# Keeping the sums of w1 in DRAM, and moving low parts between VectorE and GpSimd, in an attention and two-MoE kernel

### Which function is being tuned?

```python
kv = einsum('bhsd,bhse->bhde', k, v)              # batch 4, 8 heads, seq 576, head_dim 64
o = einsum('bhsd,bhde->bhse', q, kv)
o = o / sqrt(mean(o * o, -1) + 1e-6) * g_norm      # -> x: 2304 tokens x 512
h = x @ w_in                                       # 512 x 2048
x = (maximum(h, 0) + alpha * minimum(h, 0)) @ w_out
P = exp(x @ w_gate - max)                          # 8 experts
for _ in range(8):
    P /= P.sum(1, keepdims=True) + 1e-9
    P /= P.sum(0, keepdims=True) + 1e-9
    P *= N / E
for e in range(8):                                 # w1[e]: 512 x 1024, w2[e]: 1024 x 512
    out += P[:, e:e+1] * (maximum(x @ w1[e], 0) @ w2[e])
```

### What does the change do?

- T1 to T4 of w1, high and low parts, are stored in DRAM (`w1c`) by the caching pair and loaded by the units of the two later pairs (two transfers of 512 KB a unit). These units no longer make them, and their load of w1 leaves out the 128 KB that only the sums used.
- In the later pairs GpSimd makes the low parts of all four gated sums (M5, M6, M3, M7 in this order); VectorE made those of M5 and M7 before.
- In the caching pair the sums of w2 stand on VectorE behind C22's low part, and ScalarE's copy of them behind that of M5.
- The splits of S4 and A22 for the last stage are made 5 and 4 units before the end of the stage ahead, in place of its last unit, and their high parts lie in a free part of `x_parts`.
- GpSimd's low part of w1 in the later pairs waits for all products of two units before, not for M7 of the unit before.

```diff
 ...
         def high(s, i):
+            if s == STAGES - 1 and i in (S4, A22):
+                return x_parts[:, KH + (i == A22), 0:2 * BLK].rearrange("p (k c) -> p k c", k=KH)
             return slot(ring_parts, s, HIGH_AT[i])
 ...
         def low(s, i):
 ...
         LATE_SUMS_AT = {14: (S1,), 13: (S2,), 12: (S3,), 11: (S4,)}
-        LATE_SPLITS_AT = {10: (A11,), 9: (A12,), 8: (S2,), 7: (S1,), 6: (S3,), 0: (S4, A22)}
+        LATE_SPLITS_AT = {10: (A11,), 9: (A12,), 8: (S2,), 7: (S1,), 6: (S3,), 5: (S4,), 4: (A22,)}
 ...
                 for i in range(2):
-                    sp.dma_start(raw1[:, u % 2, KT * i:KT * (i + 1), :], first[i].rearrange("(k p) c -> p k c", p=P))\
-                        .then_inc(raw1_in[u % 2], 16)
+                    k = KH if u >= FIRST_S and i == 0 else 0
+                    sp.dma_start(raw1[:, u % 2, KT * i + k:KT * (i + 1), :],
+                                 first[i].rearrange("(k p) c -> p k c", p=P)[:, k:, :]).then_inc(raw1_in[u % 2], 16)
+
+            def store_first_sums(u):
+
+                ch, b = u - MLP_UNITS, u % 2
+                sp.wait_ge(t_lo, u + 1)
+                for h, t in enumerate((w1h, w1l)):
+                    sp.dma_start(w1c[ch, :, h, :, :], t[:, b, T1:, :].bitcast(F32)).then_inc(w1_out[b], 16)
+
+            def load_first_sums(u):
+
+                ch, b = chunk(u) % STAGE_UNITS, u % 2
+                sp.wait_ge(w1_out[b], 32 * (ch // 2 + 1))
+                if u < FIRST_S + 2:
+                    sp.wait_ge(w1_out[b], 32 * (STAGE_UNITS // 2))
+                sp.wait_ge(m_done, PRODUCTS * (u - 1))
+                for h, t in enumerate((w1h, w1l)):
+                    sp.dma_start(t[:, b, T1:, :].bitcast(F32), w1c[ch, :, h, :, :]).then_inc(w1_in[b], 16)
             def load_second(u):
 ...
                         load_first(u + 2)
+                    if caches(u):
+                        store_first_sums(u)
+                    if u == FIRST_S - 1:
+                        load_first_sums(u + 1)
                     if caches(u - 1):
 ...
                     load_first(u + 2)
+                    load_first_sums(u + 1)
                     for f in range(4):
 ...
                         load_first(u + 2)
+                    if u + 1 < UNITS:
+                        load_first_sums(u + 1)
                     if u < UNITS and n % CHUNKS == 1 and CHUNKS <= n < CHUNKS * (2 * EXPERTS - 1):
 ...
                 pool.wait_ge(b_hi, u + 1)
-                if u >= 1:
+                if u >= FIRST_S:
+                    pool.wait_ge(m_done, PRODUCTS * (u - 1))
+                elif u >= 1:
                     pool.wait_ge(m_done, PRODUCTS * (u - 1) + M7 + 1)
 ...
                                         ALU.subtract).then_inc(b_lo, 1)
+                if u >= FIRST_S:
+                    return
                 pool.wait_ge(t_hi, u + 1)
 ...
             for u in range(FIRST_S):
-                differences(u + 1)
+                if u + 1 < FIRST_S:
+                    differences(u + 1)
                 if caches(u - 1):
 ...
                 if u > FIRST_S:
+                    sum_low(u - 1, M5, s1r[:, :], 1)
                     sum_low(u - 1, M6, s2r[:, :], 2)
                     sum_low(u - 1, M3, graws[:, AT2[M3], 1, :], 3)
-                if u + 1 < UNITS:
-                    differences(u + 1)
+                    sum_low(u - 1, M7, graws[:, AT2[M7], 1, :], 4)
                 if u == FIRST_S:
 ...
             def sums_high(u):
                 sc.wait_ge(t_ready, 4 * u + 4)
+                if caches(u - 2):
+                    sc.wait_ge(w1_out[u % 2], 32 * ((u - 2 - MLP_UNITS) // 2 + 1))
                 nc.scalar.activation(w1h[:, u % 2, T1:, :].rearrange("p m c -> p (m c)"),
 ...
                 if makes:
-                    if u + 1 < UNITS:
-                        sums_high(u + 1)
                     if len(splits) > 1:
 ...
                 take_gT(u, 3)
-                if caches(u - 1):
-                    weight_sums_high(u - 1)
                 take_x2(u, 2)
 ...
                     rest_high(u - 1, C22)
-                if 1 <= u < UNITS - 1:
+                if 1 <= u < FIRST_S - 1:
                     sums_high(u + 1)
 ...
                 nc.scalar.activation(m5s[:, :], side_bank(u), ACT.Copy).then_inc(snap, 1)
+                if caches(u - 1):
+                    weight_sums_high(u - 1)
                 take_x2(u, 3)
 ...
                     dve.wait_ge(t2_out, 32 * STAGE_UNITS)
+                else:
+                    dve.wait_ge(s_lo, 4 * (v - 1) + 1)
                 nc.vector.tensor_tensor(s1r[:, :], c21[:, :], c22[:, :], ALU.add).then_inc(ssum, 1)
 ...
                 if v >= 1:
-                    dve.wait_ge(s_lo, 2 * (v - 1) + 1)
+                    dve.wait_ge(s_lo, 4 * (v - 1) + 2)
                 nc.vector.tensor_tensor(s2r[:, :], s1r[:, :], g11r[:, :], ALU.subtract).then_inc(ssum, 1)
 ...
                     .then_inc(ssum, 1)
-
-            def sum_low(u, m, src, n):
-
-                k = AT2[m]
-                dve.wait_ge(s_hi, 4 * chunk(u) + n)
-                nc.vector.tensor_tensor(gparts[:, k, 1, :], src, gparts[:, k, 0, :].bitcast(F32), ALU.subtract)\
-                    .then_inc(s13_lo, 1)
 ...
                 if not uses:
+                    take_rest(w, C22)
                     weight_sums(w)
-                    take_rest(w, C22)
                     take_sum(u, 0)
 ...
                         finish_block(w, M2, C11)
-                    sum_low(w, M5, s1r[:, :], 1)
                     evict(w, M6)
-                    sum_low(w, M7, graws[:, AT2[M7], 1, :], 4)
                 for i in LATE_SUMS_AT.get(made, ()):
 ...
                     side_split(u, C11)
-                    if caches(u - 1):
-                        weight_sums(u - 1)
                     if u == 0:
 ...
                     take_rest(u - 1, C22)
+                if caches(u - 1):
+                    weight_sums(u - 1)
                 take_sum(u, 0)
 ...
                 elif i == M6:
-                    pe.wait_ge(t_lo, u + 1)
+                    if u < FIRST_S:
+                        pe.wait_ge(t_lo, u + 1)
+                    else:
+                        pe.wait_ge(w1_in[u % 2], 32 * (chunk(u) // 2 + 1))
                     pe.wait_ge(snap, 3 * u + 1)
 ...
                     pe.wait_ge(g_lo, 3 * v + {M1: 1, M2: 2, M4: 3}[m])
-                elif m in (M6, M3):
-                    pe.wait_ge(s_lo, 2 * v + (1 if m == M6 else 2))
-                else:
-                    pe.wait_ge(s13_lo, 2 * v + (1 if m == M5 else 2))
+                else:
+                    pe.wait_ge(s_lo, 4 * v + {M5: 1, M6: 2, M3: 3, M7: 4}[m])
                 for d in range(2):
 ...
         args.append(nc.dram_tensor(f"in_{name}", a.shape, mybir.dt.from_np(a.dtype), kind="ExternalInput").ap())
+    w1c = nc.dram_tensor("w1c", (EXPERTS * CHUNKS, P, 2, 4, KW), F32, kind="Internal").ap()
     w2c = nc.dram_tensor("w2c", (EXPERTS * CHUNKS, P, PRODUCTS, 2, DH2), F32, kind="Internal").ap()
 ...
     out = nc.dram_tensor("out", (N, D), F32, kind="ExternalOutput").ap()
-    moe_program(nc, *args, w2c, gt, out)
+    moe_program(nc, *args, w1c, w2c, gt, out)
     result = run_bass_kernel_spmd(nc, [arrays], core_ids=[0])
     return result.results[0]["out"]
```

More of the change, by code:

```diff
@@ L69, with moe_program @@
 FACTOR_OF = {M1: 0, M2: 1, M3: 2, M5: 3, M7: 4, M4: 5, M6: 6}
-def moe_program(nc, q, k, v, g_norm, w_in, w_out, alpha, w_gate, w1, w2, w2c, gt, out):
+def moe_program(nc, q, k, v, g_norm, w_in, w_out, alpha, w_gate, w1, w2, w1c, w2c, gt, out):
     ctx = ExitStack()
@@ L247, in moe_program @@
         t2_out = sem("t2_out")
+        w1_out = [sem(f"w1_out{i}") for i in range(2)]
+        w1_in = [sem(f"w1_in{i}") for i in range(2)]
         w2_in = [sem(f"w2_in{i}") for i in range(PRODUCTS)]
@@ L255, in moe_program @@
         s_lo = sem("s_lo")
-        s13_lo = sem("s13_lo")
         b_done = sem("b_done")
```

### What did one profiled run look like?

One profiled execution on the slowest core, in us unless ns is written; L12 is line 12 of the kernel. 1 busy time (PEld: TensorE's weight loads), 2 busy tenths in 40 slices (PEclk: granted clock), 3 DMA queues, 4 the chain that ended last, 5 costly groups with the idle time before them and its releaser, 6 DMA issues. The chain is left out here.

```text
span 1989.9 us, 30668 instructions
## 1 busy us (share of the span) xinstructions
PE 1935.2 (97%) x10836; PEld 1797.2 (90%) x10836; DVE 1464.1 (74%) x2313; ACT 892.9 (45%) x1564; POOL 1507.9 (76%) x1156
## 2 busy tenths in 40 slices
PE   8899999999999999999999999999989999999997
PEld 7889898888888888888899999999989999999996
DVE  4655556554666554566689989999898898998996
ACT  5644444444444444444444444444444444444442
POOL 2766566555767777777789899899987989989983
PEclk9999999999999999999999999999999999999998
DMA  9422222122555555555665655555555566565553
GB/s 242 120 75 65 64 66 73 58 70 91 178 163 175 184 190 176 178 182 179 192 186 166 172 154 166 164 164 157 163 146 173 162 174 159 160 176 164 162 159 96
DMA packets 295639, 295.73 MB, mean 149 GB/s; under 512 B 18080, under 2 KB 223040, under 8 KB 295488
## 3 DMA queue, kind: packets, MB, share of 16 engines
q1 hardware_dynamic: 294768, 293.74, 50.3%
q10 hardware_dynamic: 720, 0.03, 0.0%
HBM read 230.19 MB, written 63.51 MB: 148 GB/s over the span
## 5 line engine op out<-in xcount | busy, mean ns | idle before, releaser
L1587 PE MATMUL ps<-ring_parts,w1h 128*128 128x384 f32 x1680 | 572.8, 341 | 6.1 <-DVE hh L1119 2.8
L1590 PE MATMUL ps<-ring_parts,w1l 128*128 128x384 f32 x1680 | 563.8, 336 | 0.0
L1291 DVE TENSOR_TENSOR eacc<-ps,eacc 128x384 f32<-128x384 f32 x500 | 310.8, 646 | 73.3 <-PE ps L1655 73.3
L657 POOL TENSOR_TENSOR w1l<-raw,w1h 128x768 fp32r<-128x768 f32 x120 | 225.6, 1880 | 180.0 <-PE ps L1590 178.8
L1587 PEld LDWEIGHTS ps<-ring_parts,w1h 128*128 128x128 f32 x1680 | 316.2, 188 | 34.8 <-DVE g11r L1235 12.0
L1589 PE MATMUL ps<-x_parts,w1h 128*128 128x384 f32 x960 | 322.9, 336 | 0.0
L1653 PE MATMUL ps<-gparts,w2f 128*128 128x384 f32 x896 | 305.5, 341 | 15.4 <-DVE eacc L1291 9.6
L1590 PEld LDWEIGHTS ps<-ring_parts,w1l 128*128 128x128 f32 x1680 | 316.2, 188 | 0.0
L661 POOL TENSOR_TENSOR w1l<-tt,w1h 128x1024 fp32r<-128x1024 f32 x120 | 311.5, 2596 | 0.1
L1655 PE MATMUL ps<-gparts,w2f 128*128 128x384 f32 x896 | 300.4, 335 | 0.0
L1654 PE MATMUL ps<-gparts,w2f 128*128 128x384 f32 x896 | 300.4, 335 | 0.0
(11 more groups left out here) (151 smaller groups left out, 3641.3 us busy)
## 6 DMA issues: line engine op xcount, KB each, us to landing
w2f<-w2c SPq DMA_DIRECT2D x448, 256.0 KB, 2.8
raw<-in_moe_w SPq DMA_DIRECT2D x256, 256.0 KB, 3.5
w2c<-w2p SPq DMA_DIRECT2D x96, 256.0 KB, 2.7
w2c<-t2h SPq DMA_DIRECT2D x32, 512.0 KB, 2.9
w2c<-raw_parts SPq DMA_DIRECT2D x32, 512.0 KB, 2.9
raw<-in_moe_w_in SPq DMA_DIRECT2D x48, 256.0 KB, 3.1
raw<-in_moe_w_out SPq DMA_DIRECT2D x48, 256.0 KB, 2.8
x<-gt SPq DMA_DIRECT2D x16, 384.0 KB, 8.7
```

The lines of the kernel that those rows point to most:

```text
L657: nc.gpsimd.tensor_tensor(w1l[:, u % 2, B22:T1, :].rearrange("p m c -> p (m c)"), r[:, KW:4 * KW], w1h[:, u % 2, B22:T1, :].rearrange("p m ...
L1291: nc.vector.tensor_tensor(dst, src, dst, ALU.add).then_inc(e_taken, 1)
L1587: nc.tensor.matmul(bank, wh, xh, start=i in (M1, M2, M5) and kt == 0, stop=False, skip_group_check=True)
L1590: last = nc.tensor.matmul(bank, wl, xh, start=False, stop=kt == KH - 1, skip_group_check=True)
```

### How long did it take before?

| | |
|---|---|
| time, median of 3 runs | 1988.55 us (1987.55 to 1992.14) |
| the profiled execution | 1991.72 us, its span 1989.9 us |
| TensorE (PE) busy | 1935.2 us, 97% |
| VectorE (DVE) busy | 1464.1 us, 74% |
| GpSimd (POOL) busy | 1507.9 us, 76% |
| ScalarE (ACT) busy | 892.9 us, 45% |
| DMA | 295.73 MB, mean 149 GB/s |

### What was expected?

The prediction took TensorE to bound the kernel: 1988.55 - 9 (idle time near the next factors) - 1 (caching pair) + 1 (start of late units and tail) = 1979.5 us, range 1969 to 1988.

### What happened to the run time?

New time over old: 1.0038, so close to no change.

The changed kernel takes 1995.71 us (median of 6 runs, 1994.10 to 1997.57) against 1987.92 us before (6 runs, 1985.41 to 1992.14): ratio 1.0038, 95% interval 1.0025 to 1.0051. It is slower by 7.8 us, 0.4%. The profiled execution took 1994.1 us, its span 1992.3 us. The profiled one of before was among its slower ones, so the two spans differ by 2.4 us only; what follows is read per stretch and per unit.

What follows compares the result with a forecast made beforehand.

Steps and rivals of the forecast that it cites:

- M5's low part fits into the 1.05 us: GpSimd, later pairs: M5's low part fills its 1.05 us idle wait for ScalarE, so M6's low part comes no later.
- where TensorE is busy for 100.00 of 100 us nothing can be won: Full stretches of the last two pairs: 565 matmuls per 100 us at 100.00 us busy, so no gain there.
- The 1.95 us taken off VectorE: Each of 64 units: low parts of M5 and M7, 0.907 and 1.040 us, leave VectorE for GpSimd.
- The 9 us to be won in 1200 to 1500 us: Where VectorE also makes the next stage's factors: 9 of TensorE's 12.9 us idle time taken back.
- The caching pair may win 1 us from the later sums of w2: Caching pair: making w2's sums later may win 1 us.
- The load of DMA: Later pairs: loads grow some 60 GB/s on 163, DMA share from near 0.6 to an estimated 0.8, still hidden.
- The strongest way to the other side: TensorE waits 0.2 us in each of 64 units, caching pair waits for its stores: 1993 us; slower given 0.10.

### Why was the prediction wrong?

A gain of 9 us was forecast (1979.5 us, at most 1988) and the kernel became 7.8 us slower, 1995.71 us.

- **Main cause: the order of two low parts on GpSimd, which the prediction took as free.** GpSimd makes the low part of the factor of product M5 ahead of that of M6 in each of 64 units. The prediction argued that M5's low part fits into the 1.05 us in which GpSimd was idle ahead of M6's, so that M6's would come no later. TensorE indeed never had to wait for it in the full stretches. What was missed is what VectorE did in that idle time: its third gated sum (`g12r - s2r`, both in SBUF) ran in 0.56 us because GpSimd was idle, and took 1.26 us once GpSimd worked beside it. That step lies in the ring of VectorE and TensorE that sets the length of a unit, and lengthened it from 14.56 to 15.1 us. With M6's low part put first and nothing else changed, the sum was back at 0.56 us and the kernel took 1959.45 us, 36.3 us less. With M7's low part back on VectorE, and M5's still first on GpSimd, it took 1998.50 us.
- **The prediction held that where TensorE is busy for 100.00 of 100 us nothing can be won. That was wrong, and with it the unspoken premise that VectorE sets no limit there.** Before, 565 matmuls per 100 us were 14.9 us a unit, set by a ring: VectorE from M7's eviction to g11r (10.90 us), then TensorE from product M5 to the second-layer M7 (4.0 us). TensorE comes to M5 only when g11r, VectorE's gating of block C11, is there. The busy time hid it, since a matmul's end is modelled. The weight loads told it, with 3.4 us of waits for g11r in 19 units of 1600 to 1900 us. At 12 matmuls in 2.08 us, 84 take 14.56 us; with the short ring 579 fitted.
- **The 1.95 us taken off VectorE (the low parts of M5 and M7) stood outside this ring**, just ahead of VectorE's wait for M7, which grew from 1.32 to 3.16 us. With both low parts back on VectorE the kernel took 1964.93 us and a full stretch still held 579 matmuls. They count only while the next factors are made: there this kernel had 560 matmuls per 100 us, against 578 with them on GpSimd and M6's first.
- **The 9 us to be won in 1200 to 1500 us, where VectorE also makes the next factors, were nearly right**: TensorE's idle time fell from 12.9 to 5.5 us, 7.5 us won even with the long ring.
- **"The caching pair may win 1 us from the later sums of w2" had the wrong sign.** With these sums back at their old places the kernel took 1985.33 us, 10.4 us less. About 5 us are lost while VectorE also works the gates (546 matmuls against 572 in 500 to 620 us), and 4 to 5 at the end of the pair. There VectorE's first gated sum waits 3.3 us for the store of the last sums, then its first eviction 2.6 us for the stores of the output, which stand behind it in the queue, and TensorE 4.3 us for that eviction. How much of the loss each of these waits makes was not tried apart. VectorE's own time in 620 to 980 us did fall, from 203 to 151 us, and TensorE held 1761 matmuls against 1753: almost nothing to win there.
- **The load of DMA was estimated well and hides**: a busy share of 0.8 was forecast, 0.71 to 0.75 measured at 215 to 239 GB/s in the later pairs, and with the same traffic the swapped order ran at 579 matmuls per 100 us. At the end of the caching pair, with a share of 0.93 at 307 GB/s in 1000 to 1020 us, it does not quite hide.
- **The strongest way to the other side, which the prediction priced at 1993 us, lies near the result by luck: its mechanism was another.** It let TensorE wait for M6's low part or for transfers; TensorE waited for VectorE's g11r, 0.2 us in each of 56 units, and its weight load ahead of it 0.5 us.

The account: with both costs taken out (M6's low part first, w2's sums at their old places) the kernel took 1950.52 us, 37 us below 1987.9. Two sources can be told from rows: the gating of block C22 at 0.56 in place of 0.90 us, which shortens the ring from 14.90 to 14.56 us and makes 64 x 0.34 = 21.8 us, as GpSimd now finishes its low part of w1 before this gating starts; and TensorE's 12.9 us of idle time near the making of the next factors. They leave some 3 us unexplained. The first of them is read from the timelines; no run put GpSimd's sums of w1 back alone. The order on GpSimd then gave back 36.3 us and the move of w2's sums 10.4 (8.9 with the order mended), and so the change ended slower. Among the gates, where the move costs 5 us, TensorE waited 8.3 us in place of 4.7; why was not taken apart further.

The Trainium skill, "SBUF — State Buffer", section "SBUF: two separate sides", says that VectorE and GpSimd arbitrate for a shared pair of ports, an exclusive lock held for a whole instruction, and that a VectorE operation with two SBUF inputs needs it against a GpSimd operation that reads SBUF. The traces here agree in the main: the second and third gated sums, of two SBUF tensors each, took 1.26 us beside GpSimd's low parts, and the block sum that reads PSUM took 0.55. The long ones look like a wait and not like a slower run: in the changed kernel they ended at 1650.99 and 1652.29 us, 0.41 and 0.42 us behind the GpSimd instructions beside them (1650.58 and 1651.87), and the gating of C22 before ended at 1648.38, 0.41 us behind GpSimd's low part of w1. The fourth, which started at 1653.07 us, 0.09 us before the instruction beside it ended, took 0.55 us too.

### What carries over to other kernels?

Before work is put into a helper engine's idle slot, look at what the neighbour that contends with it does in that slot, and whether that is in the ring that sets the period: here an order of two instructions was worth 36 us, and the load taken off an engine ahead of its own wait nothing, as long as the engine had that wait. In a pipelined loop, measure the period (the same instruction one unit later) against the count of matmuls times their cadence rather than trust a busy share of 100%, and follow the ring through the short waits of the weight loads.

### What did the runs show of the hardware that was not expected?

- The same 128x384 fp32 subtraction of two SBUF tensors on VectorE took 0.56 us beside an idle GpSimd and 1.26 us behind and beside GpSimd's own subtraction, and GpSimd's own took 1.33 us where such a sum of VectorE was running as it started, and 1.01 us where none was. Operations of VectorE with one input in PSUM kept their 0.55 us.
- The profile shows TensorE's matmuls busy for 100.00 us per 100 at 565 matmuls and also at 579. The count tells the 2.4% apart, and so does the busy time of the weight loads, 97.14 against 99.66 us.
- 92 MB more of DMA traffic (388.01 against 295.73 MB), at 230 GB/s in the later pairs, left TensorE's cadence at 0.173 us a matmul.
- At the end of the caching pair TensorE of the changed kernel waited 4.3 us for one eviction. Behind that wait the granted clock was 0.50 in 1010 to 1014 us, the lower of its two levels, 2.4 and 1.2 GHz, with the matmuls 0.32 us apart in place of 0.17, and 1.00 in 1016 to 1018; the mean of 1000 to 1020 us was 0.83. With w2's sums at their old places in this kernel it was 1.00 there; the kernel before, with the sums at their old places too, had 0.91 in 980 to 1000 us.
